# First product of a feed-forward step as 64-row matmuls on the two halves of the array

## What was changed

The first product of a step is issued as matmuls of 64 rows. In the first half of the step the lower half of the array (partitions 0 to 63) works for block 0 and the upper half for block 1; then TensorE waits on a semaphore until the last two of these have finished, and the halves change blocks. A new operand `a_twin` has the rounded rest channels in both halves; the low part of the weights of the rest channels is multiplied with it, by one half for each block, and no longer with the low part of the operand. A step has 18 matmuls of 64 rows in place of 10 of 128 rows. TensorE waits for both splits of the operand before it begins a layer of a tile; ScalarE writes `a_twin` beside the upper 64 rows of `a_rest`, three roundings a layer and tile in place of two.

```diff
+LOW, HIGH = slice(0, REST), slice(REST, P)
...
+        a_twin = [sb(f"a{n}_twin", [P, TILE], F32R) for n in (1, 2)]
...
-            def main_products(layer, j, ops):
-                hi, lo, w = a_hi[ops], a_lo[ops], win[layer]
-                for b in range(PER_STEP):
-                    dst = ph[:, j % 2, b]
-                    f = slice((PER_STEP * j + b) * P, (PER_STEP * j + b + 1) * P)
-                    nc.tensor.matmul(dst, w[:, 0, f], hi[:], start=True, stop=False)
-                    nc.tensor.matmul(dst, w[:, 1, f], hi[:], start=False, stop=False)
-                    nc.tensor.matmul(dst, w[:, 0, f], lo[:], start=False, stop=False)
-
-            def rest_products(layer, j, ops):
-                rest, w = a_rest[ops], win[layer]
-                for b in range(PER_STEP):
-                    dst = ph[:, j % 2, b]
-                    f = slice((PER_STEP * j + b) * P, (PER_STEP * j + b + 1) * P)
-                    nc.tensor.matmul(dst, w[:, 2, f], rest[:], start=False, stop=False)
-                    mm = nc.tensor.matmul(dst, w[:, 3, f], rest[:], start=False, stop=True)
+            def half_product(layer, j, b, rows, w, operand, first=False, final=False):
+                f = slice((PER_STEP * j + b) * P, (PER_STEP * j + b + 1) * P)
+                return nc.tensor.matmul(ph[:, j % 2, b], win[layer][rows, w, f], operand[rows, :],
+                                        start=first, stop=final)
+
+            def products(layer, j, n, ops):
+                hi, lo, rest, twin = a_hi[ops], a_lo[ops], a_rest[ops], a_twin[ops]
+                for w, operand in ((0, hi), (1, hi), (0, lo), (2, rest)):
+                    first = w == 0 and operand is hi
+                    half_product(layer, j, 0, LOW, w, operand, first=first)
+                    half_product(layer, j, 1, HIGH, w, operand, first=first)
+                half_product(layer, j, 0, LOW, 3, twin).then_inc(halves_swapped, 1)
+                half_product(layer, j, 1, HIGH, 3, twin).then_inc(halves_swapped, 1)
+                pe.wait_ge(halves_swapped, 2 * n + 2)
+                for w, operand in ((0, hi), (1, hi), (0, lo), (2, rest)):
+                    final = w == 2
+                    half_product(layer, j, 0, HIGH, w, operand, final=final)
+                    mm = half_product(layer, j, 1, LOW, w, operand, final=final)
                 mm.then_inc(h_ready, 1)
...
                 if split is not None:
-                    pe.wait_ge(split, 2 * tile + 1)
-                main_products(layer, j, ops)
-                if split is not None:
                     pe.wait_ge(split, 2 * tile + 2)
-                rest_products(layer, j, ops)
+                products(layer, j, n, ops)
...
-                copy(a_rest[0][:], conv[:, 1], in_rounded)
+                copy(a_rest[0][0:REST, :], conv[0:REST, 1], in_rounded)
+                copy(a_twin[0][:], conv[:, 1], in_rounded)
...
-                copy(a_rest[ops][:], mid[:, 1], mid_rounded)
+                copy(a_rest[ops][0:REST, :], mid[0:REST, 1], mid_rounded)
+                copy(a_twin[ops][:], mid[:, 1], mid_rounded)
...
-                second = a_rest[ops][REST:P, :]
-                nc.vector.tensor_tensor(second, full[REST:P, 1], second.bitcast(F32),
+                ve.wait_ge(rounded, 3 * t + 3)
+                nc.vector.tensor_tensor(a_rest[ops][REST:P, :], full[REST:P, 1], a_twin[ops][REST:P, :].bitcast(F32),
                                         ALU.subtract).then_inc(split, 1)
```

More of the change, by code:

```diff
@@ L159, in conv_ffn_ffn @@
         y_stored = sem("y_stored")
+        halves_swapped = sem("halves_swapped")
         h_ready = sem("h_ready")
@@ L387, in _ @@
             mm.then_inc(taps_spread, 1)
-            pe.wait_ge(in_split, 1)
+            pe.wait_ge(in_split, 2)
             pe.wait_ge(weights_ready, 1)
[L391 to L395, removed]
+            products(0, 0, 0, 0)
+            products(0, 1, 1, 0)
             pe.wait_ge(taps_ready, 1)
@@ L587, in low_main @@
             def low_main(ops, full, rounded, split, t):
-                ve.wait_ge(rounded, 2 * t + 1)
+                ve.wait_ge(rounded, 3 * t + 1)
                 nc.vector.tensor_tensor(a_lo[ops][:], full[:, 0], a_hi[ops][:].bitcast(F32),
@@ L593, in low_rest @@
             def low_rest(ops, full, rounded, split, t):
-                ve.wait_ge(rounded, 2 * t + 2)
-                second = a_rest[ops][REST:P, :]
-                nc.vector.tensor_tensor(second, full[REST:P, 1], second.bitcast(F32),
+                ve.wait_ge(rounded, 3 * t + 3)
+                nc.vector.tensor_tensor(a_rest[ops][REST:P, :], full[REST:P, 1], a_twin[ops][REST:P, :].bitcast(F32),
                                         ALU.subtract).then_inc(split, 1)
```

## The program it belongs to

```python
x = attn_out.reshape(B * S, D)          # 16384 x 192
h = x @ w_in_1;  g = h - np.tanh(h);      x = g @ w_out_1
h = x @ w_in_2;  r = np.maximum(h, 0.0);  y = (r * r) @ w_out_2
```

## Baseline

| | before |
|---|---|
| time, median of 2 runs | 2421.59 us |
| profiled execution: time, span | 2421.18 us, 2419.2 us |
| mean granted TensorE clock | 0.997 |
| PE busy | 2385.6 us (99%), 11780 matmuls |
| PEld busy (weight loads, under PE) | 2033.9 us (84%) |
| DVE busy | 1693.8 us (70%) |
| ACT busy | 1262.6 us (52%) |
| POOL busy | 68.1 us (3%) |

### One profiled run, no edit

How to read it: one execution, slowest core, us unless ns; L and a number is a source line. 1 busy time by engine, 2 the same in 40 slices (tenths; PEclk the granted TensorE clock), 3 DMA queues, 4 the chain that set the end, 5 groups by cost and what they waited for, 6 DMA issues and landing times.

```text
span 2419.2 us, 31563 instructions
## 1 busy us (share of the span) xinstructions
PE 2385.6 (99%) x11780; PEld 2033.9 (84%) x11780; DVE 1693.8 (70%) x1702; ACT 1262.6 (52%) x1480; POOL 68.1 (3%) x55
## 2 busy tenths in 40 slices
PE   5999999999999999999999999999999999999999
PEld 4788888888888888888888888888888888888888
DVE  8767677677776676767767766777667677677755
ACT  3555555555555555555555555555555555555554
POOL 8200000000000000000000000000000000000000
PEclk9999999999999999999999999999999999999999
DMA  5100000000000000000000000000000000000000
GB/s 133 25 16 3 13 15 15 15 15 0 15 15 15 15 0 15 15 15 15 8 7 15 15 15 15 0 15 15 15 15 2 13 15 15 15 15 7 0 7 14
DMA packets 158754, 36.95 MB, mean 15 GB/s; under 512 B 136209, under 2 KB 156689, under 8 KB 158737
## 3 DMA queue, kind: packets, MB, share of 16 engines
q1 hardware_dynamic: 156624, 36.46, 6.9%
q10 hardware_dynamic: 2112, 0.26, 0.1%
HBM read 24.12 MB, written 12.58 MB: 15 GB/s over the span
## 4 chain that ended last, share of the span: by engine, by line
PE 97%; DVE 2%; ACT 0%; issue 0%; DMA 0%; SPq 0%; DVEq 0%; ACTq 0%
PE py L335 16%; PE ph L275 10%; PE ph L284 10%; PE ph L276 10%; PE ph L277 10%; PE ph L285 10%; PE py L337 7%; PE py L316 5%; PE py L315 5%; PE py L318 5%; PE py L317 5%; PE py L314 5%; DVE conv L621 1%; DVE g_lo L584 1%; DVE g L575 0%
## 5 line engine op out<-in xcount | busy, mean ns | idle before, releaser
L584 DVE TENSOR_TENSOR g_lo<-g,g_hi 128x1024 fp32r<-128x1024 f32 x512 | 633.4, 1237 | 270.1 <-ACT g_hi L418 139.0
L424 ACT ACTIVATE act<-ph 128x1024 f32<-128x1024 f32 x512 | 524.8, 1025 | 550.7 <-PE ph L285 550.7
L335 PE MATMUL py<-wout,g_hi 128*128 128x384 f32 x2048 | 597.8, 357 | 0.3 <-DVE g_lo L584 0.3
L337 PE MATMUL py<-wout,g_lo 128*128 128x192 f32 x2048 | 512.5, 250 | 0.0
L577 DVE SCALAR_TENSOR_TENSOR g<-ph,act 128x1024 f32<-128x1024 f32 x256 | 313.6, 1225 | 217.0 <-ACT act L424 217.0
L575 DVE TENSOR_TENSOR g<-ph,act 128x1024 f32<-128x1024 f32 x256 | 313.4, 1224 | 203.9 <-ACT act L424 203.9
L275 PE MATMUL ph<-a_hi,win 128*128 128x512 f32 x1024 | 410.9, 401 | 16.7 <-DVE a_lo L590 16.0
L437 ACT ACTIVATE g_hi<-act 128x1024 fp32r<-128x1024 f32 x256 | 272.3, 1064 | 286.2 <-PE py L337 201.4
L284 PE MATMUL ph<-a_rest,win 128*128 128x512 f32 x1024 | 409.3, 400 | 4.1 <-DVE a_rest L597 4.1
L276 PE MATMUL ph<-a_hi,win 128*128 128x512 f32 x1024 | 407.7, 398 | 0.0
L277 PE MATMUL ph<-a_lo,win 128*128 128x512 f32 x1024 | 406.5, 397 | 0.0
(11 more groups left out here) (52 smaller groups left out, 1783.4 us busy)
## 6 DMA issues: line engine op xcount, KB each, us to landing
x_squares<-in_x SPq DMA_DIRECT2D x252, 64.0 KB, 2.2
out_y<-y_out SPq DMA_DIRECT2D x32, 384.0 KB, 2.7
raw_out<-in_moe_w_out SPq DMA_DIRECT2D x8, 384.0 KB, 4.6
raw_in<-in_moe_w_in SPq DMA_DIRECT2D x8, 256.0 KB, 3.4
raw_in<-in_moe_w_in SPq DMA_DIRECT2D x16, 128.0 KB, 3.8
x_squares<-in_x ACTq DMA_DIRECT2D x4, 64.0 KB, 2.9
taps_raw<-in_weight SPq DMA_DIRECT2D x1, 0.2 KB
```

Of the source, the lines that this page charges most:

```text
L335: nc.tensor.matmul(py[:, c, 0:2 * channels], g_hi[:, j % 2, toks], wout[1][:, f, :], start=f == 0, stop=False)
L337: mm = nc.tensor.matmul(py[:, c, 0:channels], g_lo[:, j % 2, toks], wout[1][:, f, 0:channels], start=False, stop=f == blocks - 1)
L424: nc.scalar.activation(act[:, j % 2], src, ACT.Relu if layer else ACT.Tanh).then_inc(act_ready, 1)
L584: nc.vector.tensor_tensor(g_lo[:, j % 2], g[:, j % 2], g_hi[:, j % 2].bitcast(F32), ALU.subtract).then_inc(g_lo_ready, 1)
```

## Timing with the edit

The kernel now needs 10.7% more time.

The changed kernel takes 2680.57 us (2 runs, 2680.29 to 2680.85) against 2421.59 us: ratio 1.107, 95% interval 1.105 to 1.109, slower by 259 us, or 0.506 us for each of the 512 steps. The profiled execution took 2680.85 us with a span of 2678.4 us; the mean granted TensorE clock was 0.999 (0.997 before), so the clock plays no part.

A forecast was written before the change was run, and what follows sets the result against it. The prediction took TensorE as the bound, 97% of the chain of waits. Per step, wait 0.30 plus form changes 0.18 less saved slot 0.23 gave +0.25 us, times 512 128 us: 2550 us, 8 times in 10 within 2400 to 2740.

The forecast's parts named there:

- the direction: Whole kernel: slower by over 2% was given a chance of 0.66, within 2% 0.17, faster by over 2% 0.17.
- the size: Whole kernel: a loss of 0.25 us a step over 512 steps, 128 us in all.
- the two halves would run side by side: First product: if both array halves overlap at the present pace, 9 pairs of half-height matmuls take the place of 10 matmuls.
- the other case, near 3400 us: First product: the halves don't overlap, giving 8 more matmuls a step and near 3400 us; called a small chance.
- The gain of one slot in ten: First product: 9 pairs for 10 matmuls save 0.23 us a step, 119 us in all.
- The wait was put at 0.30 us a step: Middle of each step: waiting for the last matmul, restarting and loading weights not hidden under a matmul cost 0.30 us.
- the mis-sized term for the changes of form: Each step: going from full-height to half-height matmuls and back may empty the array, 0.09 us each, 0.18 a step.
- The start from idle: TensorE: a start from empty costs 0.16 us over the pace, read at half clock; half was taken for each form change.
- The further roundings on ScalarE: ScalarE: the extra copies come twice a tile and lie off the path; no cost was added for them.

## Looking back

### Why the direction was right and the size was half of it

The main cause: the change puts three breaks into a TensorE stream that had none. By the kernels' times the wait for TensorE's own matmuls in the middle of a step cost 178 us and the two changes between full-height and half-height matmuls 181 us; what was left of the saved slot, one in ten of the first product, gave back 101 us. The three prices come from taking the parts away one after the other: 2680.57 us as changed, 2502.10 us with each half kept at its block and no wait, 2321.05 us with the second product in halves too, 2422.38 us for the kernel before. (The two kernels between leave out some products and repeat others.) Taken so, the prices add up to the 258 us between the first and the last by their making; that each names its cause is shown by two kernels with one kind of break alone. The wait put into the kernel before, with every matmul at full height, cost 166 us, and a single pair of halves in a step, without a wait, made it 88 us slower (2510.32 us), where two changes of form at 0.38 us a step (195 us) less a saved slot at 0.23 (119 us) give 76.

- That the two halves would run side by side, at the pace of one full matmul, was right: a pair takes 0.23 us. The price put on the other case, near 3400 us, had no part in it. The Trainium skill says the same in TensorE: Matmul & The Clock Gate, Part 3: matmuls in different tiles of the array run concurrently, with starts about 4 ns apart. The trace agrees in the first product of the changed kernel, where a merged pair lasts as long as one matmul (0.39 to 0.40 us); with everything in halves the starts lay 0.04 us apart.
- The gain of one slot in ten was put at 119 us, 0.23 us a step, and in a step it is there: 4.67 us before, 4.43 us with everything in halves. That the whole kernel in halves gained only 101 us does not speak against this term. That kernel waits 7.6 us for `mid`, the copy of the first layer's result (it comes to it earlier, by the shorter step, and asks for both parts at once; which of the two makes the wait was not separated), and 28.2 us for the splits of the first operands against 16.0 + 4.1 = 20.1 us before.
- The wait was put at 0.30 us a step, 154 us; it cost 0.35, or 178. The estimate took 0.16 us for the last matmul's end, 0.04 for the start after it and about 0.10 for the weights. The trace shows 0.48 us from the last pair to the next, of which 0.08 lie behind the end of its record, and then 0.11 more, where the first weights are loaded with their matmul (both start at 1241.33) and not under the one before.
- The step that failed is the mis-sized term for the changes of form: "I take half of that, 0.09, for each". Measured, it is about 0.19 us for each, 0.38 a step (4.81 us with changes of form and no wait, 4.43 without either) against 0.18 in the prediction: 195 us in place of 92. By the kernels' times it is 181 us, which is low in part by the wait for `mid` just told. The start from idle that the estimate began with, 0.16 us, was the nearer figure; halving it had no row behind it. That the full figure comes near is partly luck: it was read where matmuls followed each other at 0.43 us, and at the pace of 0.23 us the first distance behind the wait was 0.11 us too long. Of the 131 us from 2550 to 2681 this term misses 103 and the wait 24; the few that remain were not followed up.

That it is the form that costs, and not the border between two products, is shown twice. With a single pair at the end of the first product and no wait the kernel took 2510.32 us, almost the 2502.10 us with nine pairs; the gaps lay on both sides of that pair, and the border with full height on either side had none. With halves everywhere both borders ran on at the pace. All halves here came in pairs that write two banks of PSUM, so whether a single half-height matmul would pay the same is not shown.

The weight loads show what happens at such a break: the first load of the other form starts 0.36 us after the last one ended, together with its matmul, where it otherwise starts one matmul earlier. The Trainium skill states in TensorEngine Tiling (Array Packing), Key Properties, that changing the tiling mode, and not merely the tile, drains the TensorE. The traces agree that such a change costs time, about 0.19 us each; what the array does inside is not seen in them.

The further roundings on ScalarE (1262.6 us busy before, 1296.1 after) were put off the path, and that was right: ScalarE has 0% of the chain.

### What to carry to other kernels

Count the breaks of a dense TensorE stream before the matmuls that are saved: here a wait for TensorE's own last matmul cost 0.32 to 0.35 us and each change between full-height and half-height matmuls about 0.19 us, while a saved 512-column matmul was worth 0.23. A pair of halves cost as much as one full matmul, so halves pay where many slots are saved for each change of form, or where the whole stream stays in one form. Whether a transition is free or dear is seen from the distance of two starts across it and from when its weight load starts.

### What the runs showed of the hardware that was not expected

- The wait costs nearly the same at full height (166 us) as between halves (178 us).
- With everything in halves the two matmuls of a pair of the second product started 0.04 us apart (1223.69 and 1223.73 us), and pairs still followed at 0.23 us. 22532 weight loads in 2319.8 us, nearly twice the 11780 of before, did not slow the stream.
- A change of form costs in both directions alike: in a step of the first layer 0.19 us from full height to halves, 0.20 back.
